# The first sequence in three steps of 256 tokens instead of two of 384, and the order of the tiles around them

**Profiler page.** One profiled execution on the slowest core, in us unless ns is written; L12 is line 12 of the kernel. 1 busy time (PEld: TensorE's weight loads), 2 busy tenths in 40 slices (PEclk: granted clock), 3 DMA queues, 4 the chain that ended last, 5 costly groups with the idle time before them and its releaser, 6 DMA issues.

```text
span 1002.2 us, 24648 instructions
## 1 busy us (share of the span) xinstructions
PE 976.5 (97%) x10904; PEld 841.9 (84%) x10904; DVE 453.0 (45%) x802; ACT 363.7 (36%) x687; POOL 132.4 (13%) x213
## 2 busy tenths in 40 slices
PE   5699999999999999999999999999999999999998
PEld 4698999988888888889999888888888888888886
DVE  7778787886767543433435222222232222222222
ACT  1554745445353444333346331221221221222222
POOL 2639402010202001000006410000000000000000
PEclk9899999999999999999999999999999999999999
DMA  6472131321211010000014100000000000000000
GB/s 219 142 257 88 50 120 42 112 88 50 87 50 41 3 54 1 1 1 1 1 49 142 48 0 1 32 1 1 32 1 1 32 1 0 32 1 1 32 1 32
DMA packets 17546, 46.18 MB, mean 46 GB/s; under 512 B 2336, under 2 KB 3360, under 8 KB 17440
## 3 DMA queue, kind: packets, MB, share of 16 engines
q1 hardware_dynamic: 17088, 44.14, 13.3%
q10 hardware_dynamic: 352, 0.47, 0.1%
HBM read 38.70 MB, written 4.72 MB: 43 GB/s over the span
## 4 chain that ended last, share of the span: by engine, by line
PE 91%; DVE 4%; issue 2%; ACT 1%; DMA 1%; ACTq 0%; DVEq 0%
PE h_ps L514 49%; PE acc_ps L538 33%; PE att_ps L428 4%; DVE rkwd L612 2%; PE att_ps L438 1%; DVE A L598 1%; PE att_ps L412 1%; PE att_ps L481 1%; PE att_ps L465 1%; PE att_ps L452 1%; DVE rkwd L629 1%; DMA rkwd<-rkw_in 1%; ACT G L834 0%; DVE A L585 0%; DVE act L653 0%
## 5 line engine op out<-in xcount | busy, mean ns | idle before, releaser
L514 PE MATMUL h_ps<-XH,W_rest 128*128 128x512 f32 x720 | 231.3, 389 | 0.0
L538 PE MATMUL acc_ps<-G,W 128*128 128x384 f32 (+1 forms) x1008 | 217.6, 359 | 0.0
L514 PE MATMUL h_ps<-XH,W 128*128 128x384 f32 (+1 forms) x672 | 208.2, 369 | 0.0
L538 PEld LDWEIGHTS acc_ps<-G,W 128*128 128x128 f32 x1008 | 181.0, 188 | 17.3
L661 DVE TENSOR_TENSOR G<-act,G 128x512 fp32r<-128x512 f32 (+1 forms) x184 | 123.3, 670 | 156.0 <-ACT G L834 155.7
L834 ACT ACTIVATE G<-act 128x512 fp32r<-128x512 f32 (+1 forms) x184 | 109.4, 594 | 191.1 <-PE acc_ps L538 86.8
L656 DVE TENSOR_TENSOR act<-act,h_ps 128x512 f32<-128x512 f32 x72 | 49.6, 688 | 282.2 <-ACT act L823 282.2
L514 PEld LDWEIGHTS h_ps<-XH,W_rest 128*128 128x128 f32 x720 | 135.2, 188 | 28.0
L823 ACT ACTIVATE act<-h_ps 128x512 f32<-128x512 f32 x72 | 43.1, 598 | 278.0 <-PE h_ps L514 278.0
L514 PE MATMUL h_ps<-X_lo,W_rest 128*128 128x512 f32 x360 | 140.0, 389 | 0.0
L514 PEld LDWEIGHTS h_ps<-XH,W 128*128 128x128 f32 x672 | 124.7, 189 | 14.0
(11 more groups left out here) (69 smaller groups left out, 669.7 us busy)
## 6 DMA issues: line engine op xcount, KB each, us to landing
rkwd<-rkw_in SPq DMA_DIRECT2D x47, 384.0 KB, 3.6
rkwd<-v_in SPq DMA_DIRECT2D x16, 384.0 KB, 3.1
W_raw<-w_in SPq DMA_DIRECT2D x16, 384.0 KB, 4.9
W_rest_raw<-w_in SPq DMA_DIRECT2D x10, 576.0 KB, 3.7
out<-X SPq DMA_DIRECT2D x18, 256.0 KB, 2.2
W_first_raw<-w_in SPq DMA_DIRECT2D x2, 576.0 KB, 4.3
X<-Y SPq DMA_DIRECT2D x15, 72.0 KB, 2.7
rkwd<-rkw_in ACTq DMA_DIRECT2D x1, 384.0 KB, 5.2
```

The lines of the kernel that those rows point to most:

```text
L514: last = nc.tensor.matmul(h_ps[i][:, 0:w], weights(second, f, wp, half * DM + k * P), X_lo[:, k, STARTS[t]:STARTS[t] + w] if xp else XH[:, ...
L538: last = nc.tensor.matmul(acc_ps[:, k, 0:w], weights(second, f, wp, at + k * P), G[buffer(n)][:, gp, 0:w], start=(f == 0 and p == 0), stop ...
```

**Old kernel.**

| what | value |
|---|---|
| time, median of 3 runs | 1003.83 us (1003.45 to 1004.51) |
| the profiled execution | 1003.96 us, span 1002.2 us |
| PE busy | 976.5 us, 97% of the span |
| DVE busy / ACT busy / POOL busy | 453.0 / 363.7 / 132.4 us |
| PE busy in 0 to 10, 10 to 20, 20 to 30, 30 to 40 us | 2.60, 7.39, 6.92, 6.99 us |
| PE busy in 40 to 50, 50 to 60, 60 to 70 us | 6.64, 9.41, 10.00 us |
| granted PE clock in the same three stretches | 0.58, 0.91, 1.00 |

**Reference program.**

```python
# r, k, v, w: (4, 8, 768, 48); u: (8, 48)
for t in range(S):
    cur = np.einsum('bhd,bhe->bhde', u[None] * kt, vt)
    y[:, :, t] = np.einsum('bhd,bhde->bhe', rt, state + cur)
    state = wt[:, :, :, None] * state + np.einsum('bhd,bhe->bhde', kt, vt)
...
x = attn_out.transpose(0, 2, 1, 3).reshape(3072, 384)
h = x @ w_in                               # (384, 2048)
g = h * np.clip(h + 3.0, 0.0, 6.0) / 6.0
x = g @ w_out                              # (2048, 384)
out = ((x @ w_a) * (x @ w_b)) @ w2_out     # (384, 1536) twice, (1536, 384)
```

**Change tried.** The first sequence is cut into three steps of 256 tokens; the other three keep two steps of 384, so there are nine steps. The blocks of the first layer become 256, 512, 512, 512, 512, 256 and 512 tokens, where they were 384, 384, 512, 512, 512, 384 and 384. In the first step the odd slots use the attention's own PSUM banks and the even ones the banks that the layers use later; there DVE raises both halves before it copies any scores. The first block's sixteen tiles stand in the places of steps 1 and 2, from place 0; place 0 of step 3 has no tile, and from its place 1 on the tiles stand as before, one place later than the first block's. Bonus products of step 1 move into step 0, DMA loads, weight splits and splits of tokens are given other places, and the loops take their widths from the step. The diff, cut to its core:

```diff
-NTAKEN = NSLOT - 2
-SEG = S // 2
-NCS = SEG // C
-NSTEP = 2 * B
+
+NTAKEN, NHIGH = TOP - 1, 3
+STEPS = tuple((0, 256 * i, 256) for i in range(3)) + tuple((b, 384 * i, 384) for b in range(1, B) for i in range(2))
+NSTEP = len(STEPS)
+MAXSEG = 384
 NPLACE = 8
-SUMS = (2 * NCS, 2 * NCS - 2)
 
...
-BLOCKS1 = (384, 384, 512, 512, 512, 384, 384)
+BLOCKS1 = (256, 512, 512, 512, 512, 256, 512)
...
         def hi_after(t):
 
-            if t < 4:
-                return NF1 * t - 5
-            return NMIX + 2 if t == 4 else first_of(t - 1) + 6
+            if t <= 2:
+                return NF1 * t - 1
+            return NF1 * t - 5 if t <= NMIXB else max(first_of(t - 1) + 6, NMIX + 2)
 
         def lo_after(t):
-            return hi_after(t) + 1 if t < 4 else hi_after(t)
...
             for s in range(NSTEP):
                 for i in range(NPLACE):
-                    n = NPLACE * (s - 1) + i - 1
-                    yield s, i, n if n >= 0 else None
+                    n = NPLACE * (s - 1) + i - (s > 2)
+                    yield s, i, None if s == 0 or (s, i) == (3, 0) else n
             yield NSTEP, 0, NMIX - 1
...
+        def banks(s, x, slot):
+
+
+            return (att_ps[x], 1024, 0) if s or slot % 2 else (mlp_ps, 4 * 512, 1024 * x)
+
+        def bank(s, x, slot, g):
+            return att_ps[x][:, g] if s or slot % 2 else mlp_ps[:, 2 * x + g]
+
+        def h_bank(i, w):
+            return h_ps[i - 1][:, 0:w] if i else mlp_ps[:, KT, 0:w]
...
             for s in range(NSTEP):
-                fills = (((0,), (), (1,)), (range(2, 8), (8,), (9,)), (range(10, NF1), (), ()))[s] if s < 3 else ((), (), ())
+                fills = (((0, 1), (), ()), (range(2, 8), (8,), (9,)), (range(10, NF1), (), ()))[s] if s < 3 else ((), (), ())
+
+                if s == 0:
+                    pool.wait_ge(s_up[1], NL)
+                elif s == 1:
+                    pool.wait_ge(s_xlo, KT)
...
                 pe.wait_ge(s_bonus[x], 5 * (s + 1))
-                if s:
+                if s == 1:
+                    pe.wait_ge(s_sum[x], sums_before(1))
+                elif s:
                     pe.wait_ge(s_yeven, 3 * (s - 1) + 2 + x)
                     pe.wait_ge(s_yodd, 6 * (s - 1) + 4 + 2 * x)
...
                                                     start=True, stop=True)
                 last.then_inc(s_slot[x], 1)
 
             def level(s, x, slot):
                 r_at, L = place_of(s, x), LEVELS[slot]
-                pe.wait_ge(s_taken[x], NTAKEN * s + slot)
+
+                if s:
+                    pe.wait_ge(s_taken[x], NTAKEN * s + min(slot, NTAKEN))
+                    if slot == TOP:
+                        pe.wait_ge(s_high[x], NHIGH * s + 1)
+                elif slot > 1:
+                    pe.wait_ge(s_taken[x], slot - 1)
...
+                if s == 0 and i < TOP - 1:
+                    for x in range(2):
+                        raise_level(s, x, i)
+                    for x in range(2):
+                        if i == 0:
+                            take_first(s, x)
+                        else:
+                            take_scores(s, x, i)
+                elif s == NSTEP:
                     pass
                 elif i == 0:
                     for x in range(2):
                         take_first(s, x)
+                        if s == 1 and x == 0:
+                            split_lo(0)
                         raise_level(s, x, FIRST)
-                    if s == 1:
-                        split_lo(0)
...
-                if s:
+                if keys is rkwd:
                     act.wait_ge(s_sum[x], sums_before(s))
+                elif s:
+                    act.wait_ge(s_slot[x], NSLOT * (s - 1) + FIRST + 1)
...
-                m = NPLACE * s + i - 6
-                if i in (TOP - 1, TOP):
-                    return ()
-                return range(max(m - 2 if i == TOP + 1 else m, 0), min(m + 1, NF1))
+                return {(0, 3): (0,), (0, 6): (1,), (1, 0): (2,), (1, 1): (3, 4), (1, 2): (5,), (1, 3): (6, 7), (1, 6): (8, 9),
+                        (1, 7): (10,), (2, 0): (11,), (2, 1): (12,), (2, 2): (13,), (2, 3): (14, 15)}.get((s, i), ())
...
                     gate_hi(n - 1)
+                if s == 1 and i == 0:
+                    split_hi(0)
                 for m in fills_at(s, i):
                     fill_hi(m)
+                if s == 0 and i in (2, 3):
+                    bonus(1, i - 2)
...
-                elif i == 7 and s + 1 < NSTEP:
+                elif i == 7 and 0 < s < NSTEP - 1:
                     bonus(s + 1, 0)
-                if s == 1 and i == 0:
-                    split_hi(0)
...
                     take_y(s, 1)
-                    if s == 0:
-                        bonus(1, 1)
-                for t in range(1, 4):
+                if (s, i) == (3, 0):
+                    split_hi(1)
+                for t in range(2, NMIXB + 1):
                     if n is not None and hi_after(t) == n:
                         split_hi(t)
```

More of the change, by code:

```diff
@@ L48, with seg, width, ncs @@
 NMIX = NPLACE * (NSTEP - 1)
+NMIXB = NMIX // NF1
+def seg(s):
+    return STEPS[s][2]
+def width(s):
+    return 2 * seg(s)
+def ncs(s):
+    return seg(s) // C
+def nt(s):
+    return width(s) // P
+def token(s):
+    return S * STEPS[s][0] + STEPS[s][1]
+def begins(s):
+    return STEPS[s][1] == 0
+def ends(s):
+    return STEPS[s][1] + seg(s) == S
+def sums(s):
+    return 2 * (ncs(s) - (1 if ends(s) else 0))
 def t_base(L):
@@ L95, in build @@
                 A = [alloc(at, f"A{x}", [P, 2, NT, C]) for x in range(2)]
[L96 to L97 removed]
+                Y3 = alloc(at, "Y3", [P, MAXSEG])
+                carry = [alloc(at, f"carry{x}", [P, 2, 2, D]) for x in range(2)]
                 mask = alloc(at, "mask", [P, NL - 2, HALF], i32)
@@ L133, in build @@
         s_taken = [sem(f"slot_taken{x}") for x in range(2)]
+        s_high = [sem(f"high_slot_taken{x}") for x in range(2)]
         s_up = [sem(f"level_raised{x}") for x in range(2)]
@@ L214, in first_keys @@
             free = TOK - S
-            if (s + 1) * SEG <= free:
+            if token(s) + seg(s) <= free:
                 return X, KT * TOK, x * TOK + free
@@ L228, in sums_before @@
         def sums_before(s):
-            return sum(SUMS) * (s // 2) + SUMS[0] * (s % 2)
+            return sum(sums(i) for i in range(s))
         def places():
@@ L292, in pack, with load_slices @@
                 for half in range(2 if s else 1):
-                    dst = X[64 * half + 48:64 * half + 64, :, s * SEG:(s + 1) * SEG]
-                    sp.dma_start(dst, Y3[64 * half:64 * half + 48, :]).then_inc(s_pack, 16)
+                    dst = X[64 * half + 48:64 * half + 64, :, token(s):token(s) + seg(s)]
+                    sp.dma_start(dst, Y3[64 * half:64 * half + 48, 0:seg(s)]).then_inc(s_pack, 16)
             def place_begins(s, i):
                 sp.wait_ge(s_slot[1], NSLOT * s + (i if i <= TOP else i + 1))
[L300 to L303, removed]
+            def load_slices(s, i):
+                for n in {(0, 2): (0,), (0, 3): (1,), (1, 0): (2, 3, 4), (1, 1): (5, 6), (1, 2): (7,), (1, 3): (8,), (1, 4): (9,),
+                          (1, 5): (10,), (1, 6): (11,), (1, 7): (12,), (2, 1): (13, 14), (2, 2): (15,)}.get((s, i), ()):
+                    load_slice(n)
+            for x in range(2):
+                load_r(0, x)
+                load_k(0, x)
             for x in range(2):
@@ L307, in _ @@
             sp.dma_start(ident, ident_d).then_inc(s_ident, 16)
-            for s in range(NSTEP + 1):
-                if s:
-                    pack(s - 1)
+            for i in range(1, 5):
+                place_begins(0, i)
+                if i == 1:
+                    load_r(1, 0)
+                    load_k(1, 0)
+                elif i == 2:
+                    for x in range(2):
+                        load_v(0, x)
+                elif i == 3:
+                    load_r(1, 1)
+                    load_k(1, 1)
+                else:
+                    for x in range(2):
+                        load_w(1, x)
+                load_slices(0, i)
+            for s in range(1, NSTEP + 1):
+                pack(s - 1)
                 if s == NSTEP:
                     break
+                load_slices(s, 0)
                 for i in range(1, NPLACE):
@@ L328, in _ @@
                             load_v(s, x)
-                    for n in range(i - 2, i - 1) if s == 0 and i > 1 else range(2 * i + 2, 2 * i + 4) if s == 1 and 2 <= i <= 6 else ():
-                        load_slice(n)
+                    load_slices(s, i)
             for n in range(NF1, NF1 + NF2):
@@ L461, in own_chunks @@
                     pe.wait_ge(s_sum[x], sums_before(s + 1))
-                for c in range(NT):
+                for c in range(nt(s)):
                     for g in range(2):
                         for h in range(2):
```

(74 more changed lines are left out.)

125 lines of the change are left out of this document (64 added, 61 removed).

**After the run.** The kernel needs nearly the same time, 0.35% more.

The changed kernel takes 1007.66 us (median of 7 runs, 1006.76 to 1009.39) beside 1004.12 us for the kernel before in the same comparison. The ratio is 1.0035, 95% interval 1.0025 to 1.0045: it is slower by some 3.5 us. The profiled execution has a span of 1006.0 us, where before had 1002.2 us, so the profiles differ by 3.8 us.

A forecast was written before the change was run, and what follows sets the result against it. PE was taken as nearly always busy after about 60 us, so the time is its unchanged work plus losses before and between tiles: about 45 us before, 41 after, giving 999.5 us, between 994.5 and 1004.5.

The forecast's parts named there:

- The first step: Attention step that runs alone at the start: with 256 tokens ends near 29 us instead of 39, losing 20 instead of 25.
- The empty place: Place 0 of step 3, where block 1 waits for step 2's outputs: adds 4 us.
- What before lost between its tiles: Level places beside 384-token tiles last 5.65 us for some 4.9 us of PE work; three steps of before pay this.
- the prediction's own sum: Time lost before and between the tiles, all terms together: about 45 us before the change, 41 after.
- The short steps: Step 1's start costs 3 to 5 us; eight level places 0.7 each, 6 us; POOL's low weight parts perhaps 2.
- the change leaves PE's work as it was: PE's total: same attention matmuls and seven blocks of sixteen tiles; new widths add nothing while weight loads stay hidden.
- The strongest way against it: ACT and POOL hold up steps 1 and 2, the hole lowers the clock: 8 us more lost, 1008 us; no own chance.

**Why the prediction was wrong.**

The prediction said 999.5 us, faster by some 4 us; the kernel became slower by 3.5 us. The step that failed is the count of what the kernel before lost: 45 us in the prediction, 36.6 in the profile, so that there was less to win. What made the changed kernel slower than the one before is mainly the one place without a tile. The first layer's second block consists of the tokens of steps 1 and 2, so no tile of it can stand at the start of step 3, where step 2 has just ended, and PE then has only the scores of that place beside a chain of copies and multiplies on DVE. In the changed kernel step 3, the first of the second sequence, loses 4.3 us (its length less PE's work in it) against 0.8 us before. With a tile put into that place (two blocks computed from other tokens, so that it need not wait), the kernel took 1003.64 us, the same as the kernel before within the measurement (ratio 1.0002, 0.9994 to 1.0011; it also splits fewer tokens on DVE, worth at most some 0.7 us), where the changed kernel in the same comparison took 1008.91 us (1.0048). And in a kernel without the cut, where the tokens are ready long before, leaving that place empty alone moved the ratio to before from 0.9983 to 1.0025, 4.2 us.

- **The first step: right.** It was to end near 29 us and lose 20 us in place of 25; it ended at 28.69 us and lost 19.3 in place of 25.3. The prediction put this down to fewer tokens, the order of the multiplies, more PSUM banks and earlier bonus products together; but with 384 tokens and the other three as changed, step 1 began at 39.21 us, about as before (39.33), so the fewer tokens did it. Its 35.2 us for the first step of before run to the next step's second half of the heads; to the first half they are 31.9 us.
- **The empty place: its size was right, what makes it only in part.** The prediction put 4 us on the place, as a wait of the first layer's second block for step 2's outputs. That wait is there: with matmuls without use put into the empty place, which kept PE's clock at 1.00, the chain went through the packing DMA (3.82 us), the splits and DVE to the next level, and step 3 was as long as ever (47.36 us for 47.35). But the place costs as much when nothing waits for tokens (4.2 us, above): PE then has no matmuls to run beside DVE's copies and multiplies, and the tile behind them took 2.4 us more than usual, at a granted clock of 0.65 to 0.67. So an empty place costs this much without any late tokens, though its parts are not the same in the two kernels.
- **What before lost between its tiles: this step failed.** The prediction read 5.65 us from one level to the next beside tiles of 384 tokens in the third step, some 0.7 us more than PE's work there, and took it for the rule in three steps of before; with this it came to 45 us lost before in place of 36.6. The 5.65 us were one slow place. The third step of before (step 2) lost 2.2 us in all, step 3 0.8 us, and from 167 us to the end of the attention its chain is nearly all PE, with 4.70 us from one level to the next beside tiles of the same width (182.28 to 186.98 us; start us, length us, what; L428 is a level, L514 `hidden`, L538 `project`):

```profile
182.28 1.37 PE att_ps L428 x96
183.65 1.76 PE h_ps L514 x9
185.42 1.56 PE acc_ps L538 x9
186.98 1.21 PE att_ps L428 x96
```

  So the change had some 8 us less to win than was counted, and with the true figure the prediction's own sum, 41 us after, would have said slower.
- **The short steps: right in sum.** For the start of step 1, the level places of steps 1 and 2 and POOL the prediction counted 11 to 13 us; 12.7 were lost, and 10.5 before. Its equal loss for each narrower place implies that DVE's and ACT's instructions shrink about as PE's work does; in the profile a third fewer columns made the multiply 11% shorter and the small copy 17%. A part of an ACT instruction's time does not depend on its size: 320 ns for 192 columns and 267 for 128 give, by a line, some 160 ns for none. The Trainium skill says so too (VectorE: DVE Perf Modes, the section on the TRN2 errata): its row for ScalarE from PSUM is 172 cycles and one more for each column, from which an estimate at its 1.2 GHz is 303 and 250 ns, and the trace agrees within 20 ns.
- **Not named in the sum: 3 us that follow later.** The prediction held that the change leaves PE's work as it was. A ninth step puts eight more tiles beside attention. There `hidden` takes 2.27 us in the chain and 2.04 us where PE works alone, so eight times 0.23 is 1.8 us. And with 64 such tiles a block begins just where the kernel goes over to PE alone, which is one new wait of 1.3 us for ACT to take the sums of the block before it.
- **The strongest way against it** was named with 1008 us: ACT and POOL hold up the short steps, the empty place lowers the clock, and 8 us more are lost than the 41 counted. The time came out there by another way: the changed kernel lost no more than was counted (36.4 us, and some 3 us later), and it was the kernel before that lost 8 us less. The clock explains little of it, nothing in one pair of profiles and 0.9 us in another (48.21 us for step 3 in place of 47.36).

In the profiles the first step's gain of 6.0 us stands against 0.4 us more lost in step 1, 1.8 in step 2, 3.5 in step 3, 1.8 for the eight more tiles beside attention and 1.3 for the new wait. So even with the place filled little of the gain is left, and the kernel takes the same time as before; with the cut undone (eight steps of 384 tokens) the rest of the change took 1002.58 us (ratio 0.9983).

Open is how much of the multiply's slowness in the short steps (904 ns, where the first step has 698) is owed to POOL, which splits weights in the same stretch; that was not tried. About 0.9 us of the 3.8 us between the two profiles was not found either.

**What to carry to other kernels.**

Before a place or a slot is left empty in a schedule that fills one engine's gaps with another stage's work, count the chain of the other engines in it: here one empty place of 72 took back more than half of what the shorter first step had gained. A loss read from one pair of places is not the loss of every place of that kind: multiply it out and hold it against the length of the whole step. And when work moves to fill a hole, look at which engine is full in the place that it moves to: with the empty place filled, moving the six instructions that split a block's tokens by three places, away from the last weight splits, took the kernel from 1.0036 to 1.0002 of the time before.

**What the runs showed of the hardware that was not expected.**

- A lowered clock behind an empty place cost little in one kernel and lay on the chain in another. In the changed kernel the nine matmuls behind it took 3.84 us in place of 2.27; with the clock kept at 1.00 by matmuls without use the step was no shorter (47.36 for 47.35 us), since DVE then set its end, and in a second profile with a longer stretch at the lower level it took 48.21 us. In the kernel of 384-token steps with an empty place, a tile of 3.18 + 2.50 us in place of 1.76 + 1.56 lay on the chain.
- A tile's matmuls right behind attention's small ones take longer than where PE works alone, by about the same amount at every width: 2.27 for 2.04 us at 512 tokens, 1.76 for 1.56 at 384, 1.26 for 1.08 at 256.
- The same multiply of 512 columns on DVE took 698 ns (median of 12) in the first step, where POOL was busy for 4.8 of 16 us, and 904 ns (median of 24, 685 to 1112) in steps 1 and 2, where POOL was busy for 55.0 of 65 us. The two go together; that POOL is the cause was not tested.
